# Reordering the setup of an mLSTM + experts + GLU kernel, its first expert's weight loads and its result stores

### What is the reference?

```python
def _attn_ref(q, k, v, i_gate, f_gate, o_gate):        # per step t, for every (b, h)
    m_new = np.maximum(f_gate[:, :, t] + m, i_gate[:, :, t])
    f_stab, i_stab = np.exp(f_gate[:, :, t] + m - m_new), np.exp(i_gate[:, :, t] - m_new)
    C = f_stab * C + i_stab * outer(vt, kt)
    n = f_stab * n + i_stab * kt
    y[:, :, t] = sigmoid(o_gate[:, :, t]) * (C @ qt) / np.maximum(np.abs(n @ qt), 1.0)

def _moe_ref(x, w_gate, w1, w2):                       # 320 -> 1024 -> 320 per expert
    logits = x @ w_gate                                # greedy: largest logit first, 384 tokens per expert
    ...
    for e in range(E):
        h = np.maximum(x[assigned == e] @ w1[e], 0.0)
        out[assigned == e] = h @ w2[e]

def _moe2_ref(x, w_gate, w_val, w_out):                # 320 -> 1536 -> 320
    return (1 / (1 + np.exp(-(x @ w_gate))) * (x @ w_val)) @ w_out
```

### What was edited?

- Setup: one scan over all 768 steps with a table that restarts it at each chunk, and one over the six chunk ends, replace six pairs of scan and add. The high part of g is made and stored first, the constant halves of expR are written by ScalarE at the start from a table that VectorE makes, tile 0's turning of q and k and its scores come ahead of the tables, and the left rows of tile 0 are loaded ahead of the right rows.
- keep_busy puts matmuls of 128 x 512 whose product nobody reads between TensorE's setup steps; the run of such products before the first expert goes from 30 to 22.
- The first expert's third piece of w1 is loaded into a buffer of its own (which later holds prod and y), and its first piece of w2 is loaded when the expert's rows of x have arrived.
- In the first search two updates (retire, shut) stand behind the one-hot tables.
- The output rows of an expert are evicted and scattered by tile of 128 rows, each when its own last matmul is done.

```diff
@@ -178,15 +186,19 @@
-        sp.dma_start(wr[:, 0:2, :], wr_full).then_inc(s_wr, 16)
-        sp.dma_start(wr[0:TAIL, 2, :], w_router[2 * P:DM, :]).then_inc(s_wr, 16)
-        for kind in range(4):
-            sp.wait_ge((s_hi, s_lo, s_hi, s_lo)[kind], (1, 1, 2, 2)[kind])
-            sp.dma_start(gate_rows[kind].rearrange("b h s -> (b h) s"), split_tab[:, kind, :].bitcast(F32)).then_inc(s_tab, 16)
-        sp.wait_ge(s_tab, 64)
-        sp.wait_ge(s_zero, 1)
+        for kind, made, count, arrives in ((2, s_hi, 1, s_tab_g), (0, s_hi, 2, s_tab), (3, s_lo, 1, s_tab_g), (1, s_lo, 2, s_tab)):
+            if kind == 0:
+                sp.dma_start(wr[:, 0:2, :], wr_full).then_inc(s_wr, 16)
+                sp.dma_start(wr[0:TAIL, 2, :], w_router[2 * P:DM, :]).then_inc(s_wr, 16)
+            sp.wait_ge(made, count)
+            sp.dma_start(gate_rows[kind].rearrange("b h s -> (b h) s"), split_tab[:, kind, :].bitcast(F32)).then_inc(arrives, 16)
+        sp.wait_ge(s_tab_g, 32)
         sp.wait_ge(s_rows, 2)
-        for ct in range(RE):
+        load_left(0)
+        sp.wait_ge(s_tab, 32)
+        sp.wait_ge(s_sel, RE)
+        load_right(0)
+        for ct in range(1, RE):
...
@@ -210,42 +222,45 @@
         dve.memset(m_prev[:, 0:1], -1e30)
+        link(dve.memset(cut[:, :], 0.0))
+        link(dve.memset(by_chunk(cut)[:, :, 0:1], -3e38))
+        dve.wait_ge(const["ready"], const["ident_count"])
+        dve.tensor_tensor(own_row[:, :], ident[:, 0:H], ident[:, H:2 * H], ALU.add).then_inc(s_own, 1)
...
@@ -210,42 +222,45 @@
         link(dve.tensor_tensor_scan(Fc[:, :], keep[:, :], fg[:, :], 0.0, ALU.mult, ALU.add))
-        link(dve.tensor_tensor(g[:, :], ig[:, :], Fc[:, :], ALU.subtract))
-        for c in range(NC):
-            lo, hi = c * P, (c + 1) * P
-            dve.tensor_tensor_scan(G[:, lo:hi], g[:, lo:hi], g[:, lo:hi], m_prev[:, c:c + 1], ALU.max,
-                                   ALU.max).then_inc(s_G, 1)
-            dve.wait_ge(s_G, c + 1)
-            link(dve.tensor_tensor(m_prev[:, c + 1:c + 2], Fc[:, hi - 1:hi], G[:, hi - 1:hi], ALU.add))
+        dve.tensor_tensor(g[:, :], ig[:, :], Fc[:, :], ALU.subtract).then_inc(s_g, 1)
+        dve.wait_ge(s_g, 1)
+        link(dve.tensor_tensor_scan(G[:, :], cut[:, :], g[:, :], -3e38, ALU.add, ALU.max))
         g_end = by_chunk(G)[:, :, P - 1:P]
         mp = m_prev[:, 0:NC].unsqueeze(2)
-        dve.tensor_tensor(by_chunk(wint), mp.to_broadcast([BH, NC, P]), by_chunk(G), ALU.subtract).then_inc(s_presub, 1)
+        link(dve.tensor_tensor_scan(m_prev[:, 1:], by_chunk(G)[:, :, P - 1], by_chunk(Fc)[:, :, P - 1], -1e30, ALU.max, ALU.add))
+        dve.tensor_tensor(by_chunk(G), by_chunk(G), mp.to_broadcast([BH, NC, P]), ALU.max).then_inc(s_G, 1)
         dve.wait_ge(s_hi, 1)
+        dve.tensor_tensor(split_tab[:, 3, :], g[:, :], split_tab[:, 2, :].bitcast(F32), ALU.subtract).then_inc(s_lo, 1)
+        dve.wait_ge(s_G, 1)
+        dve.wait_ge(s_hi, 2)
         dve.scalar_tensor_tensor(split_tab[:, 1, :], G[:, :], -1.0, split_tab[:, 0, :].bitcast(F32), ALU.mult,
                                  ALU.subtract).then_inc(s_lo, 1)
-        dve.wait_ge(s_hi, 2)
-        dve.tensor_tensor(split_tab[:, 3, :], g[:, :], split_tab[:, 2, :].bitcast(F32), ALU.subtract).then_inc(s_lo, 1)
+        dve.tensor_tensor(by_chunk(wint), mp.to_broadcast([BH, NC, P]), by_chunk(G), ALU.subtract).then_inc(s_presub, 1)
         dve.tensor_tensor(by_chunk(wst), by_chunk(g), g_end.to_broadcast([BH, NC, P]), ALU.subtract).then_inc(s_presub, 1)
         dve.tensor_tensor(beta[:, :].unsqueeze(2), mp, g_end, ALU.subtract).then_inc(s_presub, 1)
-        dve.wait_ge(s_rows, 1)
-        dve.memset(expL[G1:G1 + 2, :, :].bitcast(F32), 1.0).then_inc(s_zero, 1)
+        dve.memset(C[:, :, :], 0.0).then_inc(s_zero, 1)
+        dve.memset(psU[:, :], 0.0).then_inc(s_zero, 1)
...
@@ -210,42 +222,45 @@
         for c in range(NC):
             dve.tensor_scalar(dbeta[:, c, :], ident[0:BH, 0:BH], beta[:, c:c + 1], None, ALU.mult).then_inc(s_dbeta, 1)
-        dve.memset(C[:, :, :], 0.0).then_inc(s_zero, 1)
-        dve.memset(psU[:, :], 0.0).then_inc(s_zero, 1)
-        dve.wait_ge(s_wT, 2)
         for n, dst in enumerate((W_INT, W_ST)):
-            src = psS[n][:, 0:NC * BH].rearrange("p (c b h) -> p b c h", c=NC, b=B)
+            dve.wait_ge(s_wT, 2)
+            src = psX[:, n * NC * BH:(n + 1) * NC * BH].rearrange("p (c b h) -> p b c h", c=NC, b=B)
...
@@ -337,10 +352,6 @@
-        act.wait_ge(s_G, NC)
-        act.activation(split_tab[:, 0, :], G[:, :], ACT.Copy, scale=-1.0).then_inc(s_hi, 1)
-        act.activation(split_tab[:, 2, :], g[:, :], ACT.Copy).then_inc(s_hi, 1)
...
@@ -371,16 +382,23 @@
+        act.wait_ge(s_own, 1)
+        for j in range(RE):
+            act.activation(expR[:, j], own_row[:, :].unsqueeze(2).to_broadcast([P, H, P]), ACT.Copy).then_inc(s_sel, 1)
+        act.wait_ge(s_g, 1)
+        act.activation(split_tab[:, 2, :], g[:, :], ACT.Copy).then_inc(s_hi, 1)
+        for half in range(2):
+            copy_qk(0, half)
+        act.wait_ge(s_G, 1)
+        act.activation(split_tab[:, 0, :], G[:, :], ACT.Copy, scale=-1.0).then_inc(s_hi, 1)
         act.wait_ge(s_presub, 1)
         act.activation(wint[:, :], wint[:, :], ACT.Exp).then_inc(s_wexp, 1)
         act.wait_ge(s_presub, 3)
         act.activation(beta[:, :], beta[:, :], ACT.Exp).then_inc(s_bexp, 1)
         act.activation(wst[:, :], wst[:, :], ACT.Exp).then_inc(s_bexp, 1)
-        act.wait_ge(s_own, 3)
-        act.wait_ge(s_rows, 2)
-        for j in range(RE):
-            act.activation(expR[0:G1, j], own_row[:, :].unsqueeze(2).to_broadcast([G1, H, P]), ACT.Copy).then_inc(s_sel, 1)
-        open_tile(0)
+        for half in range(2):
+            decays(0, half)
+        open_gates(0)
...
@@ -393,15 +411,12 @@
-        pool.memset(own_row[:, :], 0.0).then_inc(s_own, 1)
-        for kind in range(2):
-            pool.wait_ge(s_own, 1 + kind)
-            pool.affine_select(out=own_row[:, :], in_=own_row[:, :], compare_op=ALU.not_equal, fill=1.0, base=-H * kind,
-                               pattern=[[-1, H]], channel_multiplier=1).then_inc(s_own, 1)
...
@@ -393,15 +411,12 @@
         pool.memset(expL[:, :, :].bitcast(F32), 0.0).then_inc(s_rows, 1)
-        pool.memset(expR[:, :, :, :].bitcast(F32), 0.0).then_inc(s_rows, 1)
+        pool.wait_ge(s_rows, 1)
+        pool.memset(expL[G1:G1 + 2, :, :].bitcast(F32), 1.0).then_inc(s_rows, 1)
+        pool.wait_ge(s_rows, 2)
...
@@ -509,27 +524,36 @@
         pe.wait_ge(const["ready"], const["ident_count"])
         pe.wait_ge(s_init, 2)
-        turn_qk(0, 0)
+        for half in range(2):
+            turn_qk(0, half)
+        scores(0)
         pe.wait_ge(s_init, 6)
         pe.wait_ge(const["ready"], const["count"])
-        pe.wait_ge(s_wexp, 1)
+        def keep_busy(times):
+            for n in range(times):
+                pe.matmul(psI[:, :], ident_bf[:, :], ident_bf[:, :].unsqueeze(1).to_broadcast([P, 4, P]), start=True, stop=True)
+        keep_busy(6)
         for n, src in enumerate((wint, wst)):
-            if n == 1:
+            if n == 0:
+                pe.wait_ge(s_wexp, 1)
+            else:
                 pe.wait_ge(s_bexp, 2)
             for c in range(NC):
-                ins = pe.transpose(psS[n][:, c * BH:(c + 1) * BH], src[:, c * P:(c + 1) * P], ident[0:BH, 0:BH])
+                ins = pe.transpose(psX[:, n * NC * BH + c * BH:n * NC * BH + (c + 1) * BH], src[:, c * P:(c + 1) * P], ident[0:BH, 0:BH])
             ins.then_inc(s_wT, 1)
+            keep_busy(2)
         pe.wait_ge(s_dbeta, NC)
         pe.matmul(psJ[:, 0:NC * BH], onesf[:, :], dbeta[:, :, :].rearrange("p c h -> p (c h)"),
                   start=True, stop=True).then_inc(s_bT, 1)
-        turn_qk(0, 1)
+        keep_busy(1)
         pe.wait_ge(s_sel, RE)
         for half in range(2):
             exponents(0, half)
-        pe.wait_ge(s_tables, 4)
-        pe.wait_ge(s_zero, 3)
+            keep_busy(3)
+        pe.wait_ge(s_zero, 2)
         pe.wait_ge(s_wr, 32)
-        scores(0)
         for ct in range(CT):
...
@@ -580,7 +604,7 @@
-    WARM = 30
+    WARM = 22
...
@@ -650,8 +674,11 @@
-    prod = sb("prod", [P, 2, CAP], F32)
-    y = sb("y", [P, TT, DM], F32)
+    results = sb("results", [P, 2 * CAP + TT * DM], F32)
+    prod = results[:, 0:2 * CAP].rearrange("p (s c) -> p s c", s=2)
+    y = results[:, 2 * CAP:].rearrange("p (t d) -> p t d", t=TT)
+    landing = results[:, 0:F1]
...
@@ -724,21 +758,21 @@
-            return W1[:, 2 * a, :], W1[:, 2 * a + 1, :] if a < 2 else None, raw[:, s, 0:F1]
+            src = landing if isinstance(p, int) and p == 0 and n == 2 else raw[:, s, 0:F1]
+            return W1[:, 2 * a, :], W1[:, 2 * a + 1, :] if a < 2 else None, src
...
@@ -752,9 +786,15 @@
     def load(sp, p, n, w1_row=None, w2_row=None):
+        kind, a, b, c = (SHARED_PIECES if p is None else EXPERT_PIECES)[n]
+        if isinstance(p, int) and p == 0 and n == 2:
```

(82 more changed lines are left out.)

### What did one profiled run look like?

The page is one execution under the profiler, slowest core; times in us unless marked ns, Lnnn a source line. Parts: engine busy times, 40 slices in busy tenths (PEclk is TensorE's granted clock), DMA queues, the critical chain, the costliest instruction groups (busy, mean ns, idle before and its releaser), DMA issues.

```text
span 860.4 us, 17658 instructions
## 1 busy us (share of the span) xinstructions
PE 805.1 (94%) x6502; PEld 767.5 (89%) x6502; DVE 542.5 (63%) x1419; ACT 292.0 (34%) x554; POOL 132.9 (15%) x157
## 2 busy tenths in 40 slices
PE   2999999954999999999999999999999999999994
PEld 1999999952789998998999899989999999999994
DVE  6788898867767646746764676567556653653221
ACT  4455555421413321431253134213321432342221
POOL 4334334333001010201021010102010100101001
PEclk9999999955999999999999999999999999999997
DMA  6778788333204101200130022003101300310000
GB/s 113 148 157 177 162 163 171 85 102 115 94 2 124 40 25 50 100 15 23 49 113 23 0 79 83 23 16 107 38 23 49 112 8 17 104 60 24 1 1 23
DMA packets 126882, 60.54 MB, mean 70 GB/s; under 512 B 106544, under 2 KB 120112, under 8 KB 126832
## 3 DMA queue, kind: packets, MB, share of 16 engines
q1 hardware_dynamic: 124144, 51.21, 24.3%
q0 software_dynamic: 2688, 8.65, 2.7%
HBM read 50.80 MB, written 9.04 MB: 70 GB/s over the span
## 4 chain that ended last, share of the span: by engine, by line
PE 88%; DVE 7%; issue 1%; ACT 1%; DMA 1%; SPq 1%; POOL 0%; ACTq 0%; DVEq 0%; POOLq 0%
PE ps L1296 42%; PE psOut L1347 15%; PE ps L1324 8%; PE psI L476 4%; PE psR L1255 4%; PE psS L465 3%; PE psT L447 2%; PE psJ L482 2%; PE psX L507 2%; PE psE L457 1%; PE ps L1408 1%; PE psU L492 1%; PE psX L501 1%; PE psR L1284 1%; DVE shared L882 1%
## 5 line engine op out<-in xcount | busy, mean ns | idle before, releaser
L1296 PE MATMUL ps<-x_hi,Wgv 128*128 128x384 f32 x960 | 280.8, 342 | 0.7 <-DVE x_lo L1006 0.7
L1296 PE MATMUL ps<-x_lo,Wgv 128*128 128x384 f32 x576 | 193.9, 337 | 0.0
L1296 PEld LDWEIGHTS ps<-x_hi,Wgv 128*128 128x128 f32 x960 | 176.6, 188 | 1.3 <-DVE x_lo L1006 1.3
L1347 PE MATMUL psOut<-Wo,h_hi 128*128 128x320 f32 x576 | 127.8, 308 | 0.0
L1153 ACT ACTIVATE h_hi<-ps 128x384 fp32r<-128x384 f32 x96 | 47.2, 491 | 183.9 <-DVE ps L1013 183.9
L1296 PEld LDWEIGHTS ps<-x_lo,Wgv 128*128 128x128 f32 x576 | 108.3, 188 | 0.0
L1347 PEld LDWEIGHTS psOut<-Wo,h_hi 128*128 128x128 f32 x576 | 99.0, 188 | 0.0
L1324 PE MATMUL ps<-h_hi,W 128*128 128x384 f32 x320 | 93.9, 346 | 0.0
L1296 PE MATMUL ps<-x_hi,W 128*128 128x384 f32 x320 | 88.1, 340 | 1.1 <-DVE x_lo L979 1.1
L1347 PE MATMUL psOut<-Wo,h_lo 128*128 128x320 f32 x288 | 89.0, 309 | 0.0
L1013 DVE TENSOR_TENSOR ps<-prod,ps 128x384 f32<-128x384 f32 x96 | 53.8, 561 | 49.6 <-PE ps L1296 46.8
(11 more groups left out here) (199 smaller groups left out, 1285.1 us busy)
## 6 DMA issues: line engine op xcount, KB each, us to landing
raw<-in_moe_w_dram SPq DMA_DIRECT2D x16, 512.0 KB, 4.0
raw<-in_moe_w_dram SPq DMA_DIRECT2D x16, 480.0 KB, 3.6
raw<-in_moe_w_dram SPq DMA_DIRECT2D x16, 256.0 KB, 3.7
q_raw<-in_q_dram SPq DMA_DIRECT2D x24, 160.0 KB, 2.7
k_raw<-in_k_dram SPq DMA_DIRECT2D x24, 160.0 KB, 3.1
v_aug<-in_v_dram SPq DMA_DIRECT2D x24, 160.0 KB, 3.4
o_raw<-in_o_gate_dram SPq DMA_DIRECT2D x24, 160.0 KB, 3.4
x_dram<-x_sb SPq DMA_DIRECT2D x24, 160.0 KB, 2.0
```

What stands on the lines that cost most here:

```text
L1296: ins = pe.matmul(out_ap, parts(w, cols), x[:, a, :], start=(k == 0), stop=(k == len(passes) - 1))
L1347: ins = pe.matmul(psOut[t][:, 0:DM], x[:, PS + s, cols], Wo[:, f, w, :], start=(f == 0 and n == 0), stop=(f == M2 - 1 and n == 2))
```

### What were the times without the change?

| | |
|---|---|
| median time | 864.13 us (863.9 to 865.6, 3 runs) |
| the profiled execution's time | 862.24 us |
| its span in the trace | 860.4 us |
| TensorE matmul busy | 805.1 us (94%) |
| VectorE busy | 542.5 us (63%) |
| ScalarE busy | 292.0 us (34%) |
| GpSimd busy | 132.9 us (15%) |
| chain that ended last | PE 88%, DVE 7%, issue 1%, ACT 1%, DMA 1% |
| busy TensorE in 0 to 10, 10 to 21.5, 21.5 to 60 us | 1.09, 5.00, 38.47 us |
| busy TensorE in 180 to 195, 195 to 205, 205 to 215, 215 to 225 us | 6.60, 2.74, 5.25, 8.95 us |
| granted clock in 140 to 180, 180 to 215, 215 to 225 us (1.00 is full) | 0.94, 0.50, 0.93 |

### What did the forecast say?

TensorE was taken to bound tiles and experts, so gains come only where it waits or works cold: setup 4.5, before the first expert 0.5, end 1.5, together 6.5 us off 864.13, giving 857.6 us, between 855.3 and 861.0.

### Faster or slower?

The edit saved 0.71% of the run time.

The changed kernel takes 857.88 us (median of 4 executions, 856.37 to 858.78) against 864.87 us of the kernel before beside it (863.9 to 866.06); the ratio is 0.9929, with a 95% interval from 0.9908 to 0.9949, which is 6.1 us, between 4.4 and 8.0, of 864.87. The traced execution of the kernel before, with a span of 860.4 us, is one of its shorter ones; that of the changed kernel spans 855.6 us. The two traces thus differ by 4.8 us, and the table follows those 4.8; where the rest of the 6.1 lies, no trace shows.

What follows compares the result with a forecast made beforehand.

Steps and rivals of the forecast that it cites:

- The setup at 4.5 us: Setup: first output products move from 24.78 to about 20 us; of nearly 5 us gained, 4.5 counted, tiles 2 and 3 loading late.
- the scans, the writes of expR and the scores: Setup, before the first output products: scans shortened by about 1 us; expR (2.93 us) and tile 0's scores (2.08) leave the path.
- The unread products run while TensorE would wait and cost nothing.: Setup: matmuls whose product nobody reads fill TensorE's waits, at no cost in time.
- Ahead of the first expert, 0.5 us net: Eight fewer unread products free at most about 1.7 us; w2 arrives 4 us later and its splits may stall TensorE.
- The end, 1.5 us: Behind the last matmul: scattering by tile starts the first scatter 1.5 us earlier, before two further evictions.
- The other side, 866 us: Late w2 splits hold the first expert 5 us or more, tiles return setup's gain; slower by over 0.2% given 0.04.

### Why was the prediction right?

- **The total.** 857.6 us was forecast and 857.88 measured, 6.5 us of gain against 6.1 by the ratio (4.4 to 8.0). That the two times lie 0.3 us apart is partly luck: the parts measured below come to 5.5 or 6.0. The main cause is the setup: with the setup's edits alone the kernel took 861.23 us against 865.5, a gain of 4.0 us (2.3 to 5.8), and in the changed kernel the first output products of the first tile start at 19.71 us in place of 24.78.
- **The setup at 4.5 us, with the first products near 20 us.** Right: 19.71 us, and 4.1 us are left at the last tile. That loads would take some of it back was right as well, by other loads than those named, which were the rows of the next tiles: a piece of the shared weights that arrived 4.27 us behind its issue held ScalarE, and through its program order TensorE, in the sixth tile. With a smaller step two tiles earlier, the lead fell from 5.22 to 4.27 us.
- **What in the setup does it.** The forecast put the scans, the writes of expR and the scores side by side. With the second turning, its copy and the scores alone put back behind the tables, the first products start at 24.55 us, 4.84 later, and the kernel took 862.01 us: nearly the whole gain at that point needs this order. How much of it is the order's alone is open, since TensorE then also idles from 9.11 to 12.96 us, its granted clock is at half up to 20 us, and unread products at that pace stand ahead of the first products.
- **"The unread products run while TensorE would wait and cost nothing."** This step failed: it gave them neither a price nor a worth. Without them the first products still start at 19.71 us, but TensorE's clock rises to full at 28.0 us in place of 14.2, and the second tile's scores start 2.33 us later. So of the lead of 5.22 us there, 2.9 are had without the products and 2.3 with them only; at the last output product 0.9 of these 2.3 remain. And 6 of 12 executions without them took 868 to 869 us; in the two of these that were traced TensorE stayed at half pace until 50 us. Nor are they free: the first six hold the table transposes until 14.14 us, though ScalarE had finished their input at 12.93, and the first exponent product starts at 16.78 us with them, at 16.10 without. The old order with unread products was not run, so what they would bring there is open.
- **Ahead of the first expert, 0.5 us net.** The two sides were named rightly, with the gathered rows earlier and the splits of w2 later: against the kernel before, the lead grows by 1.7 us up to the first product (from 4.00 to 5.67) and falls by 1.8 up to the first product with w2 (to 3.85). Their balance is then nothing; against the run with the setup's edits alone it is 0.5 us, from token numbers to the first product with w2 (24.10 against 24.58 us). One trace each cannot decide it: two more traces with the changed first expert show 23.33 and 23.87. The eight fewer unread products need the wait of w2 for the gathered rows: without it the rows came 2.6 us later, TensorE idled 3.40 us, ran at half clock, and the kernel took 860.83 us. Moving two updates behind the one-hot tables shortened VectorE's way to these tables by 0.4 us (2.64 against 3.05) and lengthened the way behind them by 0.3 (4.46 against 4.18).
- **The end, 1.5 us.** Right: the first scatter of the last rows starts 0.40 us behind the last output product and not 1.90; with the setup's edits alone it is still 1.90.
- **The other side, 866 us**, with TensorE held for 5 us in the first expert, did not come: the waits for hidden blocks there were 0.94 us at the longest.

### What carries over to other kernels?

In a setup, ask of every step what it needs and not where it stands: work of the first tile that needs only its loads (turning, scores, constant tables) can go ahead of tables that are ready some 5 us later, and it fills TensorE's gap as well. Look at the durations of the first matmuls of a kernel against the same line later: where they are double, products that nobody reads, put into waits, may pay. Here their lack cost less than 2 us in half of the executions and some 10 us in the others, so time several. A gather that TensorE waits for can come earlier when a bulk load is held back for it, here by some 2.5 us; look also at what the late load holds up behind it, which here took most or all of it back.

### What did the runs show of the hardware that was not expected?

- TensorE, busy in all of 28 to 40 us (12.00 of 12.00) and on the way to 50, stayed at half pace in both traces of about 869 us, while in another execution of the same kernel it reached full pace at about 28 us. What decides between the two was not found and stays open.
- The granted clock reads 1.00 in such stretches, where the same scores take 2.08 us and later 1.16; in the kernel with the scores put back it reads 0.50 between 16 and 20 us. A 1.00 at the start of a trace says little without a duration beside it.
- Gathered rows landed 3.09 us behind the last issue alone and 5.65 us beside the loads of w2 (two pieces of 480 KB, for which there are raw buffers).
